# Value groups of 288 queries in the attention, four ups ahead of the downs, and layer outputs read earlier

### What does this kernel compute?

```python
q_pool = q.reshape(B, H, S // 2, 2, D).mean(axis=3)      # B=2, H=8, S=1152, D=64
scores = (q_pool @ k.transpose(0, 1, 3, 2)) / sqrt(D)
attn = softmax(scores)                                    # 576 x 1152 for each of 16 heads
x = (attn @ v)                                            # to 1152 tokens x 512
h = x @ w_in;  x = maximum(0.01 * h, h) @ w_out           # first layer, d_ff 2048
h = x @ w_in2; out = (h * tanh(softplus(h))) @ w_out2     # second layer
```

### What does the change do?

The value groups are 288 queries wide, both of them (GQ). The fifth tile of a pair is the one that holds queries of both heads, and of both groups. A pair's value blocks are spread as 2, 2, 2, 2, 2, 2, 2, 3 and 1 over nine steps, and TensorE makes the scores of a step in front of the values. VectorE's loop does the copy and the reciprocal in front of the row maximum of the same step. The probabilities' buffer pT is smaller, and the layers' small buffers lie elsewhere. The first four slopes and splits come ahead of the last output of the attention; four ups run ahead of the downs; y_of_block comes ahead of guess and gate.

```diff
-    WIDE, NARROW = 384, 192
+    GQ = NQ // 2
+    TAIL = GQ - 2 * P
-    LAG, NU, NG, NR = 3, 4, 5, 3
+    LAG, NU, NG, NR = 4, 4, 5, 3
-        pT_wide = sb(attn, "pT_wide", [P, KT, 2, 2, WIDE])
-        pT_narrow = sb(attn, "pT_narrow", [P, KT, 2, NARROW])
+        pT = sb(attn, "pT", [P, KT, 2, 2, GQ])
...
-        VALUES = [(1, 6, 9, 2), (0, 0, 2, 1), (0, 2, 3, 1), (0, 3, 5, 1), (0, 5, 6, 1), (0, 6, 8, 1), (0, 8, 9, 1),
-                  (1, 0, 3, 1), (1, 3, 6, 1)]
-        LAST_VALUES = [(1, 6, 9, 2), (0, 0, 3, 1), (0, 3, 6, 1), (0, 6, 9, 1), (1, 0, 9, 1)]
+        VALUES = [(0, 1, 3, 1), (0, 3, 5, 1), (0, 5, 7, 1), (0, 7, 9, 1), (1, 0, 2, 1), (1, 2, 4, 1), (1, 4, 6, 1),
+                  (1, 6, 9, 1), (0, 0, 1, 0)]
+        LAST_VALUES = [(0, 1, 4, 1), (0, 4, 7, 1), (0, 7, 9, 1), None, (1, 0, 9, 1)]
...
@@ scalar
-            hi_of_x(NPAIR - 1)
             def slope(u):
                 act.wait_ge(up_ready, u + 1)
-                if u == 0:
-                    act.wait_ge(pv_done, GROUPS)
...
+            for u in range(LAG):
+                slope(u)
+            hi_of_x(NPAIR - 1)
...
             for s in range(UNITS + LAG):
-                if s < NM:
+                if LAG <= s < NM:
                     slope(s)
...
+                if s >= LAG and (s - LAG) % NF == NF - 1:
+                    y_of_block((s - LAG) // NF)
                 if NM <= s < UNITS:
                     guess(s)
...
-                if s >= LAG and (s - LAG) % NF == NF - 1:
-                    y_of_block((s - LAG) // NF)
@@ vector
             for step in range(STEPS):
-                if 0 <= step - 1 < TILES:
-                    row_max(step - 1)
-                if step == 1:
-                    first_k_lo(1)
                 if 0 <= step - LATE < TILES:
                     copy_of_first(step - LATE)
                 if 0 <= step - 2 < TILES:
                     guard_sum(step - 2)
                     reciprocal(step - 2)
-                if group_ended(step) is not None:
+                if step < TILES:
+                    row_max(step)
+                if step == 0:
+                    first_k_lo(1)
+                if group_ended(step) is not None and step < STEPS - 1:
                     copy_of_values(group_ended(step))
...
+            for u in range(LAG):
+                split_leaky(u)
+            copy_of_values(GROUPS - 1)
...
+                if s >= LAG and (s - LAG) % NF == NF - 1:
+                    y_of_block((s - LAG) // NF)
                 if NM <= s - 2 < UNITS:
                     lo_of_mish(s - 2)
                 if NM <= s - 1 < UNITS:
                     mish_gate(s - 1)
-                if s >= LAG and (s - LAG) % NF == NF - 1:
-                    y_of_block((s - LAG) // NF)
@@ tensor
             for step in range(STEPS):
                 if 0 <= step - LATE < TILES:
                     transpose(step - LATE)
-                if step == STEPS - 1:
-                    up(LAG - 1)
+                if step < TILES:
+                    scores(step)
+                if step >= STEPS - LAG:
+                    up(step - STEPS + LAG)
                 if values_at(step) is not None:
                     values(*values_at(step))
-                elif 1 <= step < TILES:
+                elif step < TILES:
                     keep_warm()
-                if step < TILES:
-                    scores(step)
-                if STEPS - LAG <= step < STEPS - 1:
-                    up(step - STEPS + LAG)
```

More of the change, by code:

```diff
@@ L88, in attention_two_mlps @@
         x_sum = sb(attn, "x_sum", [P, 2, NQ])
-        pT_wide = sb(attn, "pT_wide", [P, KT, 2, 2, WIDE])
-        pT_narrow = sb(attn, "pT_narrow", [P, KT, 2, NARROW])
+        pT = sb(attn, "pT", [P, KT, 2, 2, GQ])
         attn.close()
         w_st = sb(whole, "w_st", [P, NF, 2, FW], F32R)
+        expo = sb(whole, "expo", [P, 2, BLK])
+        numer = sb(whole, "numer", [P, 2, BLK])
+        denom = sb(whole, "denom", [P, BLK])
         g_hi = sb(whole, "g_hi", [P, NG, BLK], F32R)
@@ L97, in attention_two_mlps @@
         g_raw = sb(whole, "g_raw", [P, 3, BLK])
-        expo = sb(whole, "expo", [P, 2, BLK])
-        numer = sb(whole, "numer", [P, 2, BLK])
-        denom = sb(whole, "denom", [P, BLK])
         consts, zeroed, ident_zero, ident_ready = sem("consts"), sem("zeroed"), sem("ident_zero"), sem("ident_ready")
@@ L127, in score_banks @@
             return ps[:, 0:4, 0:PIECE]
+        PLACE = {0: (0, 0, 0), 1: (0, 0, P), 2: (0, 1, 0), 3: (0, 1, P),
+                 5: (1, 0, 0), 6: (1, 0, P), 7: (1, 1, 0), 8: (1, 1, P)}
+        MIXED = 4
         def half_at(tile, h):
[L131 to L137, removed]
@@ L139, in ninth_at @@
-        def ninth_at(tile):
[L141 to L146, removed]
+            if tile % PT == MIXED:
+                return pT[:, 0:KT - 1, :, h, 2 * P:GQ]
+            g, head, c = PLACE[tile % PT]
+            return pT[:, 0:KT - 1, g, head, c + h * D:c + h * D + D]
@@ L148, in half_bank, with half_from, ninth_from @@
+        def ninth_at(tile):
+            if tile % PT == MIXED:
+                return pT[:, KT - 1, :, :, 2 * P:GQ]
+            g, head, c = PLACE[tile % PT]
+            return pT[:, KT - 1, g, head, c:c + P]
         def half_bank(h):
             return ps[:, 4 + h, :].rearrange("p (t n) -> p t n", t=KT - 1)
+        def half_from(tile, h):
+            return half_bank(h).rearrange("p t (g n) -> p t g n", g=2) if tile % PT == MIXED else half_bank(h)
         def ninth_bank():
             return ps[:, 6, 0:P]
+        def ninth_from(tile):
+            return ninth_bank().rearrange("p (h g n) -> p g h n", h=2, g=2) if tile % PT == MIXED else ninth_bank()
@@ L154, in groups_over @@
         def groups_over(tile):
             pair, t = divmod(tile, PT)
-            return max(2 * pair - 3, 0) if t < 6 else 2 * pair
+            return max(2 * pair - 1, 0) if t < MIXED else 2 * pair
         def group(g):
-            return g // 2, g % 2 * WIDE, (WIDE, NARROW)[g % 2]
-        VALUES = [(1, 6, 9, 2), (0, 0, 2, 1), (0, 2, 3, 1), (0, 3, 5, 1), (0, 5, 6, 1), (0, 6, 8, 1), (0, 8, 9, 1),
-                  (1, 0, 3, 1), (1, 3, 6, 1)]
-        LAST_VALUES = [(1, 6, 9, 2), (0, 0, 3, 1), (0, 3, 6, 1), (0, 6, 9, 1), (1, 0, 9, 1)]
+            return g // 2, slice(g % 2 * GQ, g % 2 * GQ + GQ)
@@ L168, in attention_two_mlps @@
+        VALUES = [(0, 1, 3, 1), (0, 3, 5, 1), (0, 5, 7, 1), (0, 7, 9, 1), (1, 0, 2, 1), (1, 2, 4, 1), (1, 4, 6, 1),
+                  (1, 6, 9, 1), (0, 0, 1, 0)]
+        LAST_VALUES = [(0, 1, 4, 1), (0, 4, 7, 1), (0, 7, 9, 1), None, (1, 0, 9, 1)]
         STEPS = TILES + len(LAST_VALUES)
         def values_at(step):
-            part, a, b, late = VALUES[step % PT] if step < TILES else LAST_VALUES[step - TILES]
+            now = VALUES[step % PT] if step < TILES else LAST_VALUES[step - TILES]
+            if now is None:
+                return None
+            part, a, b, late = now
@@ L396, in copy_of_last @@
                     act.wait_ge(pv_done, groups_over(tile))
-                act.copy(half_at(tile, 1)[:, 0:KT - 1, :], half_bank(1)).then_inc(last_copied, 1)
-                ninth = ninth_bank().rearrange("p (h n) -> p h n", h=2) if tile % PT == 7 else ninth_bank()
-                act.copy(ninth_at(tile), ninth).then_inc(last_copied, 1)
+                act.copy(half_at(tile, 1), half_from(tile, 1)).then_inc(last_copied, 1)
+                act.copy(ninth_at(tile), ninth_from(tile)).then_inc(last_copied, 1)
             def hi_of_x(n):
@@ L484, in _ @@
             for s in range(UNITS + LAG):
-                if s < NM:
+                if LAG <= s < NM:
                     slope(s)
-                elif s < UNITS:
+                elif NM <= s < UNITS:
                     expo_of_hidden(s)
@@ L537, in copy_of_first @@
                     dve.wait_ge(pv_done, groups_over(tile))
-                dve.tensor_copy(half_at(tile, 0)[:, 0:KT - 1, :], half_bank(0)).then_inc(first_copied, 1)
+                dve.tensor_copy(half_at(tile, 0), half_from(tile, 0)).then_inc(first_copied, 1)
             def guard_sum(tile):
@@ L550, in copy_of_values @@
             def copy_of_values(g):
-                n, first, width = group(g)
+                n, queries = group(g)
                 dve.wait_ge(pv_done, g + 1)
@@ L554, in copy_of_values @@
                     dve.wait_ge(x_lo_done, n - 1)
-                dve.tensor_copy(x_sum[:, n % 2, first:first + width], ps[:, 7, 0:width]).then_inc(x_added, 1)
+                dve.tensor_copy(x_sum[:, n % 2, queries], ps[:, 7, 0:GQ]).then_inc(x_added, 1)
             first_k_lo(0)
@@ L671, in scores @@
                             pe.wait_ge(q_moved[j], 16 * n)
-                if t == 3:
+                if t == 2:
                     if n == 0:
@@ L677, in scores @@
                         pe.wait_ge(k_split, 4 * n)
[L678 to L682, removed]
+                if t == MIXED:
+                    heads = [(0, 4 * P), (1, NQ)]
```

(14 more changed lines are left out.)

### Where does the old version spend its time?

The page is one execution under the profiler, slowest core; times in us unless marked ns, Lnnn a source line. Parts: engine busy times, 40 slices in busy tenths (PEclk is TensorE's granted clock), DMA queues, the critical chain, the costliest instruction groups (busy, mean ns, idle before and its releaser), DMA issues.

```text
span 640.2 us, 13007 instructions
## 1 busy us (share of the span) xinstructions
PE 623.1 (97%) x5244; PEld 567.9 (89%) x5244; DVE 445.3 (70%) x878; ACT 319.1 (50%) x595; POOL 245.0 (38%) x202
## 2 busy tenths in 40 slices
PE   7999999999999989999999999998999999999996
PEld 6967677677677679999999999998999999999996
DVE  4787888887787458534333356659988888888886
ACT  3777877777878533212111133336544554454542
POOL 3877867878778669400000036664000000000000
PEclk9999999999999989999999999999999999999999
DMA  6844435435313035300000013331000100000001
GB/s 173 259 128 136 109 92 144 110 109 150 101 50 100 33 101 189 105 2 1 2 0 1 1 33 132 131 101 33 2 1 1 50 1 2 1 17 34 0 1 50
DMA packets 16365, 42.97 MB, mean 67 GB/s; under 512 B 1841, under 2 KB 3377, under 8 KB 16305
## 3 DMA queue, kind: packets, MB, share of 16 engines
q1 hardware_dynamic: 16304, 42.15, 22.0%
HBM read 31.52 MB, written 2.36 MB: 53 GB/s over the span
## 4 chain that ended last, share of the span: by engine, by line
PE 89%; DVE 5%; issue 4%; ACT 1%; POOL 0%; POOLq 0%; ACTq 0%
PE ps L749 31%; PE ps L780 30%; PE ps L691 12%; PE ps L726 10%; PE ps L707 4%; DVE prob L530 2%; PE ps L650 1%; PE ps L655 1%; DVE numer L595 1%; DVE g_lo L601 0%; DVE numer L593 0%; DVE numer L614 0%; DVE expo L611 0%; DVE g_raw L617 0%; DVE g_lo L584 0%
## 5 line engine op out<-in xcount | busy, mean ns | idle before, releaser
L780 PE MATMUL ps<-g_hi,w_st 128*128 128x384 f32 x768 | 212.3, 337 | 7.0 <-DVE x_lo L623 2.8
L749 PE MATMUL ps<-x_hi,w_st 128*128 128x384 f32 x768 | 213.2, 339 | 0.0
L780 PEld LDWEIGHTS ps<-g_hi,w_st 128*128 128x128 f32 x768 | 141.0, 189 | 8.5 <-issue 3.1
L339 POOL TENSOR_TENSOR w_st<-w_raw,w_st 128x512 fp32r<-128x512 f32 x64 | 89.2, 1416 | 142.3 <-ACT w_st L420 142.3
L749 PEld LDWEIGHTS ps<-x_hi,w_st 128*128 128x128 f32 x768 | 140.7, 188 | 1.5 <-issue 1.5
L749 PE MATMUL ps<-x_lo,w_st 128*128 128x384 f32 x384 | 129.9, 338 | 0.0
L780 PE MATMUL ps<-g_lo,w_st 128*128 128x384 f32 x384 | 129.2, 336 | 0.0
L530 DVE TENSOR_SCALAR_CACHE_REDUCE prob<-ps 128x1152 f32<-128x1152 f32 x72 | 97.7, 1356 | 38.0 <-PE ps L691 38.0
L333 POOL TENSOR_SCALAR prob<-prob,recip 128x1152 f32<-128x1152 f32 x72 | 88.8, 1234 | 43.0 <-DVE recip L548 42.7
L691 PEld LDWEIGHTS ps<-k_st,q_st 64*128 64x128 f32 x960 | 66.0, 184 | 38.8 <-DVE prob L530 30.6
L389 ACT ACTIVATE prob<-prob,negmax 128x1152 f32<-128x1152 f32 x72 | 90.7, 1260 | 11.3 <-DVE prob L530 6.4
(11 more groups left out here) (57 smaller groups left out, 640.1 us busy)
## 6 DMA issues: line engine op xcount, KB each, us to landing
w_raw<-in_w_dram SPq DMA_DIRECT2D x32, 512.0 KB, 3.5
q_st<-q_raw SPq DMA_DIRECT2D x28, 288.0 KB, 4.8
k_raw<-in_k_dram SPq DMA_DIRECT2D x16, 288.0 KB, 3.2
v_all<-in_v_dram SPq DMA_DIRECT2D x16, 288.0 KB, 3.1
q_raw<-in_q_dram SPq DMA_DIRECT2D x7, 576.0 KB, 3.7
out_dram<-y_out SPq DMA_DIRECT2D x12, 192.0 KB, 2.0
q_raw<-in_q_dram SPq DMA_DIRECT2D x2, 288.0 KB, 4.6
q_first<-in_q_dram SPq DMA_DIRECT2D x2, 288.0 KB, 6.6
```

The source lines that it names most:

```text
L339: pool.tensor_tensor(w_slot(1, u % NF, c.start, c.stop), w_raw[:, u % NR, c], w_slot(0, u % NF, c.start, c.stop).bitcast(F32), ALU.subtrac ...
L749: last = pe.matmul(up_bank(u), w_slot(a, ft, kt * P, kt * P + P), (x_hi, x_lo)[b][:, kt, tokens(bk)], start=(kt == 0 and n == 0), stop=(kt ...
L780: last = pe.matmul(down_bank(dt), w_slot(a, ft, DM + dt * P, DM + dt * P + P), (g_hi, g_lo)[b][:, u % NG, :], start=(ft == 0 and n == 0), ...
```

### How fast was the old version?

| what | from the profile |
|---|---|
| profiled execution, its span | 641.98 us, 640.2 us |
| TensorE busy | 623.1 us (97%) |
| VectorE, ScalarE, GpSimd busy | 445.3, 319.1, 245.0 us |
| one up, one down in the chain of the first layer | 2.12, 2.08 us |
| granted clock in 228 to 250 us; in the other stretches | 0.92; 1.00 |
| row maximum on VectorE (L530) | 1356 ns, 72 times |
| scores' weight loads idle, waiting for L530 | 30.6 us in all |

### Faster or slower?

The kernel now needs 1.6% less time.

The changed kernel took 633.9 us (median of 4 runs, 633.78 to 635.39) against 642.5 us (now the median of 4 runs of the kernel before), a ratio of 0.9843 (95% interval 0.981 to 0.9876). Run again beside the kernel before on another chip, the ratio was 0.9867 (0.984 to 0.9894). So it is faster by 1.3 to 1.6%, inside the predicted range but by 8.6 us where the sum said 12.9.

What follows compares the result with a forecast made beforehand. TensorE, busy 623 of 640 us, was taken to set the end, so only its waits could be won. Savings of 2.4 + 1.6 + 4.1 + 2.8 + 2.0 = 12.9 us gave 629.8 us; predicted 630, range 626.5 to 635.5.

Steps and rivals of the forecast that it cites:

- the attention loop: Attention loop: blocks of 288 spread more evenly cut TensorE's waiting by 0.34 us per pair, 2.4 us over seven pairs.
- the values left behind it: After the last scores: values shrink from 9 wide and 12 narrow blocks (10.8 us) to 17 of 288 (9.2 us), 1.6 us.
- the first down: Between attention and layers: 2.3 us idle and the down's lower clock (3.86 instead of 2.08 us) both go, 4.1 us.
- the hand-over between the layers: Between the layers: downs' waits for layer outputs, 2.8 us, go because outputs are read before guess and gate.
- the end: Kernel's end: waits for the last splits, 2.0 us, go; a fourth up lengthens the split's time by a 2.1 us down.
- The danger that the prediction named: Attention loop: VectorE delays the row maximum 0.2 us in most of 72 steps, losing some 13 us; called unlikely.

### Why was the prediction right in direction and its gain too large?

The prediction added up 12.9 us from five terms: the attention loop, the values left behind it, the first down, the hand-over between the layers, and the end. The terms at the hand-overs held in whole or in part; the loop's did not, and the time lies inside the range in spite of it.

**Main cause.** The kernel became 8.6 us faster (8.1 between the two profiled executions) mainly because TensorE waits less where one part takes over from the next: 3.7 us where the layers follow the attention, 1.6 us between the layers, 2.1 us at the end, and 1.0 us of value products less behind the last scores. The first three were shown by undoing them. A slope and a split are ScalarE's and VectorE's part of a unit of the first layer; the lead is the number of ups that TensorE runs ahead of the downs. With the first slopes put back behind the last values, the stretch from the last scores to the end of the first down took 4.0 us longer; with the outputs of a block read behind guess and gate again, the last parts of the second layer's activation, the kernel lost 4.5 us from the last scores on; with a lead of three, 4.7 us. The last two exceed what the change gained at each place, since the lead and the early reading need each other and since the clock fell after the wait with the outputs read late. The 1.0 us stayed when the attention alone was changed.

**The lead and the early reading need each other.** A lead of four in the kernel before, nothing else, gave a ratio of 1.0017 (0.9996 to 1.0038), so no gain. Between the layers TensorE waited:

| lead | outputs read | wait of TensorE | next down |
|---|---|---|---|
| three | behind the gate (kernel before) | 2.85 us, for outputs | 2.16 us |
| four | behind the gate | 3.9 us, for outputs | 3.97 us |
| three | in front | 1.9 + 1.4 + 0.8 us, for splits | 2.2 us |
| four | in front (changed kernel) | 1.2 us, for outputs | 2.19 us |

Reading the outputs first makes the gates late, and only the fourth up gives them the time back. The early reading in the kernel before, with nothing else changed, was not run.

**The loop's 2.4 us: wrong.** With a pair's blocks spread more evenly, the prediction expected 0.34 us less waiting for the row maximum per pair. It took half of the time of two value blocks, 0.72 us, as that of one, and so saw 0.26 us of waiting in each of three steps of a pair. But a piece of the value product has a part that doesn't depend on its length. Timeline of the kernel before, three wide blocks and what follows:

```profile
212.79 2.16 PE L726 MATMUL ps<-pT_wide,v_all 128*64 128x384 f32 x12
214.88 0.78 PE L707 MATMUL ps<-ident,prob 64*128 64x64 f32 x18
```

Three wide blocks take 2.09 us (214.88 - 212.79) and two took 1.44, so a block takes 0.65 us and a piece 0.14 us besides. One block is then 0.79 us long, and the waiting was 0.19 us in each of three steps, 0.57 us per pair. In the changed kernel one, two and three blocks of 288 take 0.64, 1.12 and 1.61 us to the next transposes, again some 0.15 us fixed (the prediction had 0.54 and 1.08). And the one step with a single block, which the prediction left as long as such a step was before, 2.52 us, takes 2.65 (109.81 - 107.16): its values wait 0.21 us for ScalarE's copy of the tile transposed in the same step, and the next scores then come late as well. The waiting went from 0.57 to some 0.44 us per pair, and transposes and scores take some 0.17 us more per pair in the new order (0.59 + 0.98 us in a step instead of 0.65 + 0.90), which the prediction put at nothing. Together that is 0.04 us more. The period of a pair stayed: 25.37 us before, 25.40 us after, and 25.40 us with the new attention alone.

**The values left at the end: 1.0 us, not 1.6.** The same error, and one block miscounted: 9 wide and 12 narrow blocks in five pieces took 10.5 us, not 10.8; in the new order one block more lies behind the last scores, 18 of 288 in five pieces, which took 9.5 us, not 9.2.

**The first down: right, 3.7 of 4.1 us.** The prediction had the first slopes and splits no longer wait for the last values. Idle time of 2.1 us and 1.6 us of lower clock are gone; the slopes and splits of the first four units run while TensorE makes the last values. The prediction did not say why they could: by the sizes in the two programs, the first layer's small buffers (g_raw, g_hi, g_lo) lay on the probabilities' buffer, which was in use until then; the smaller buffer of the new groups ends below them, now that the second layer's small buffers come first. So the groups of 288, which gave the loop nothing, helped to make room for the gain here.

**Between the layers: 1.6 of 2.8 us.** The prediction took it that reading the outputs ahead of the gate takes the whole wait away. In the order of VectorE two operations still stand in front, the clamp and the numerator of the newest unit. Timelines of VectorE and GpSimd in the changed kernel:

```profile
433.48 0.92 DVE L606 TENSOR_SCALAR numer<-expo 128x384 f32<-128x384 f32 x1
434.43 1.52 DVE L608 SCALAR_TENSOR_TENSOR numer<-expo,numer 128x384 f32<-128x384 f32 x1
435.87 1.94 DVE L636 TENSOR_TENSOR x_lo<-ps,x_hi 128x384 fp32r<-128x384 f32 x4
...
432.88 2.66 POOL L348 TENSOR_TENSOR w_st<-w_raw,w_st 128x512 fp32r<-128x512 f32 x2 [2.64 <-ACT w_st L428]
...
445.92 2.65 POOL L348 TENSOR_TENSOR w_st<-w_raw,w_st 128x512 fp32r<-128x512 f32 x2 [4.88 <-ACT w_st L428]
```

The same two operations take 0.36 and 0.56 us later in the layer, when GpSimd is idle (means of 24 in 520 to 620 us: 359 and 561 ns). Here GpSimd splits the second layer's weights from 432.88 to 435.54 us, and they take 0.92 and 1.52 us: 1.5 us longer, more than the 1.2 us that TensorE waits. The same holds 13 us later: beside the splits of 445.92 to 448.57 us the clamp and the numerator take 0.91 and 1.52 us, and the low part that follows ends at 449.47 us, where the down of 449.51 us waited for it. VectorE had come that far behind, and so the three groups from 447.15 us on took 0.6 us more; this cost stood in no term of the prediction. That the splits are the cause is read from the overlap; no run moved them away. By the Trainium skill (SBUF — State Buffer, section "Who interferes with whom") a VectorE instruction with two inputs in SBUF contends with a GpSimd instruction that reads SBUF, and the shared ports are an exclusive lock. The trace agrees for the numerator: it reads two SBUF inputs and ends 0.4 us after the second split. The clamp reads one, and no run here shows why it is slow.

**The end: right, 2.1 of 2.0 us**, and by the mechanism forecast. Chains of the kernel before and of the changed one, from the end of the last up to the last down:

```profile
626.13 0.50 ACT expo L454
...
634.89 2.39 PE ps L780 x12
```

```profile
618.03 0.50 ACT expo L463
...
626.80 2.40 PE ps L790 x12
```

The chain on ScalarE and VectorE is 8.76 us and 8.77 us long, the same; with a lead of four one down less (2.08 us) stands in front of the last up, so it starts that much sooner. With a lead of three in the changed kernel the two waits of 1.0 us were back.

**The danger that the prediction named**, that VectorE would delay the row maximum and cost some 13 us, did not come: no time was lost in the loop beyond 0.03 us per pair.

### What carries over to other kernels?

Price a piece of work from two lengths of it in the trace, not by dividing one: what stays fixed per piece, and a new order's own cost, ate the forecast gain of the loop. A wait where one part takes over from another has several holders one behind the other; moving one operation forward, or running one unit further ahead, here only handed the wait to the next, so look at what each will wait for after the change. A change that gives nothing where it is made can still free memory for a gain elsewhere. And price an idle stretch of TensorE with what follows it: here the matmuls behind it ran at the lower clock in some kernels and not in others.

### What did the runs show that I had not expected?

The clock after a wait. After 2.1 us idle in the kernel before, the next down took 3.66 us, towards the lower of the two levels (1.2 GHz, half of 2.4); after 2.2 and 2.3 us in two variants the same kind of loss came; after 2.85 us between the layers of the kernel before it did not (2.16 us), while with the new attention alone the same wait was followed by a down of 2.74 and an up of 3.08 us; after 3.9 us the down took 3.97 us. In the stretches of 4 us looked at with such slow groups the granted clock was between 0.50 and 0.75 of full speed. Waits of 1.3 us (the new attention alone) and 1.9 us (a lead of three) were followed by downs of 2.2 us, at the full clock. So the length of the wait alone did not decide. The Trainium skill (TensorE: Matmul & The Clock Gate, Part 1) calls the lower clock the default state, which activity lifts; the trace agrees in that the matmuls came back to full speed within two groups each time.

The time of one and the same kernel also goes with its mean granted clock. Beside the lead of four, the kernel before took 641.25 to 643.14 us in its eight runs with a mean granted clock of 0.997, 643.84 to 645.33 us in three with 0.992, and 647.19 us in one with 0.989. With a lead of four its eight runs at 0.992 took 643.47 to 645.20 us, so at the same clock there is no difference between the two.

A lead of one more unit can make a wait longer: between the layers 4.0 us instead of 2.8 in the kernel that had only the lead changed. And VectorE's operations beside GpSimd's splits of weights took up to 1.5 us instead of 0.6, and TensorE waited for what came behind them.
